# A fused retention, feed-forward and expert-attention kernel: order of the first pair's loads and scores, and of low parts and maxima in the last cycles

**Profile.** The page is one execution under the profiler, slowest core; times in us unless marked ns, Lnnn a source line. Parts: engine busy times, 40 slices in busy tenths (PEclk is TensorE's granted clock), DMA queues, the critical chain, the costliest instruction groups (busy, mean ns, idle before and its releaser), DMA issues.

```text
span 459.8 us, 7429 instructions
## 1 busy us (share of the span) xinstructions
PE 451.2 (98%) x2762; PEld 391.9 (85%) x2762; DVE 265.0 (58%) x595; ACT 149.0 (32%) x343; POOL 156.7 (34%) x194
## 2 busy tenths in 40 slices
PE   7999999999999999999999999999999999999997
PEld 6899988888888888888888888888999999998885
DVE  4555851385316388732264786143547888887854
ACT  2344431111112111111131111131435677777753
POOL 2664449999600000000003000000813156665650
PEclk9999999999999999999999999999999999999999
DMA  8987415444000000000033000000152444343214
GB/s 187 245 201 178 138 47 138 137 136 137 25 1 0 1 0 0 0 0 0 0 88 74 0 1 0 0 2 0 28 144 61 113 108 98 89 109 86 67 54 177
DMA packets 65759, 32.99 MB, mean 72 GB/s; under 512 B 47552, under 2 KB 61888, under 8 KB 65728
## 3 DMA queue, kind: packets, MB, share of 16 engines
q1 hardware_dynamic: 63360, 31.99, 27.0%
q10 hardware_dynamic: 2368, 0.59, 0.6%
HBM read 19.98 MB, written 3.15 MB: 50 GB/s over the span
## 4 chain that ended last, share of the span: by engine, by line
PE 91%; DVE 4%; DMA 1%; issue 1%; ACT 1%; SPq 0%; ACTq 0%; DVEq 0%
PE ps L744 28%; PE ps L753 28%; PE ps L829 6%; PE ps L882 4%; PE ps L800 3%; PE ps L848 3%; PE ps L863 3%; PE ps L906 3%; PE ps L638 3%; PE ps L651 2%; PE ps L658 2%; PE ps L628 2%; PE ps L685 1%; DVE a_low_lo L1496 1%; DVE a L1488 1%
## 5 line engine op out<-in xcount | busy, mean ns | idle before, releaser
L1338 DVE SCALAR_TENSOR_TENSOR h_t_lo<-ps,h_t_hi 128x512 fp32r<-128x512 f32 x48 | 33.2, 692 | 124.9 <-ACT h_t_hi L1047 124.9
L1047 ACT ACTIVATE h_t_hi<-ps 128x512 fp32r<-128x512 f32 x48 | 28.7, 598 | 215.8 <-PE ps L744 215.8
L744 PE MATMUL ps<-xn_t_hi,w_hi 128*128 128x512 f32 x192 | 74.9, 390 | 0.0
L744 PE MATMUL ps<-xn_t_lo,w_hi 128*128 128x512 f32 x192 | 74.9, 390 | 0.0
L744 PE MATMUL ps<-xn_t_hi,w_lo 128*128 128x512 f32 x192 | 74.8, 390 | 0.0
L753 PE MATMUL ps<-w_hi,h_t_lo 128*128 128x512 f32 x192 | 74.8, 390 | 0.0
L753 PE MATMUL ps<-w_hi,h_t_hi 128*128 128x512 f32 x192 | 74.8, 390 | 0.0
L753 PE MATMUL ps<-w_lo,h_t_hi 128*128 128x512 f32 x192 | 74.8, 390 | 0.0
L591 POOL TENSOR_SCALAR a<-a,inv_den,weight 128x768 f32<-128x768 f32 (+5 forms) x48 | 33.9, 716 | 52.1 <-DVE inv_den L1507 26.7
L744 PEld LDWEIGHTS ps<-xn_t_lo,w_hi 128*128 128x128 f32 x192 | 36.1, 188 | 7.9 <-DVE xn_t_lo L1298 0.5
L753 PEld LDWEIGHTS ps<-w_hi,h_t_lo 128*128 128x128 f32 x192 | 36.1, 188 | 7.5
(11 more groups left out here) (149 smaller groups left out, 882.3 us busy)
## 6 DMA issues: line engine op xcount, KB each, us to landing
raw_w<-in_moe_w_ch SPq DMA_DIRECT2D x32, 256.0 KB, 2.9
k_twice_hi<-pj_hi SPq DMA_DIRECT2D x32, 96.0 KB, 2.2
k_twice_lo<-pj_lo SPq DMA_DIRECT2D x32, 96.0 KB, 2.2
out_y<-out_sb SPq DMA_DIRECT2D x12, 256.0 KB, 2.0
raw_k<-in_k SPq DMA_DIRECT2D x7, 384.0 KB, 4.9
raw_q<-in_q SPq DMA_DIRECT2D x7, 384.0 KB, 5.4
raw_v<-in_v SPq DMA_DIRECT2D x7, 384.0 KB, 3.4
q_both<-pj_hi SPq DMA_DIRECT2D x16, 96.0 KB, 2.0
```

Source lines behind the costliest of these rows:

```text
L744: mm = pe.matmul(ps[:, f % 2, :], w1[a_][:, f, kk, :], xn_t[b_][:, kk, :], start=(kk == 0 and p_ == 0), stop=(kk == KT - 1 and p_ == 2))
L1047: act.activation(h_t["hi"][:, f % 2, :], ps[:, f % 2, :], ACT.Relu).then_inc(s_hhi, 1)
L1338: dve.scalar_tensor_tensor(h_t["lo"][:, f % 2, :], ps[:, f % 2, :], 0.0, f32(h_t["hi"][:, f % 2, :]), ALU.max, ALU.subtract).then_inc(s_hl ...
```

**Timings so far.**

| | before |
|---|---|
| measured, median of 3 runs | 461.71 us (461.52 to 463.03) |
| the profiled execution, its own time | 461.87 us |
| span of its profile | 459.8 us |
| PE busy | 451.2 us (98%) |
| DVE, ACT, POOL busy | 265.0, 149.0, 156.7 us |
| chain that ended last | PE 91%, DVE 4%, DMA 1%, issue 1%, ACT 1% |
| granted PE clock, 40 slices | 9 tenths or more in all |

**Task.**

```python
state = gamma * state + einsum('bhd,bhe->bhde', k[:, :, t], v[:, :, t])       # B=2, H=8, S=768, D=64
y[:, :, t] = scale * einsum('bhd,bhde->bhe', q[:, :, t], state)
...
xn = (x - mu) / sqrt(var + 1e-06) * g_ln
x = x + maximum(xn @ w_ch1, 0.0) @ w_ch2                                      # 512 -> 2048 -> 512
...
topk = argpartition(-(x @ w_gate), 2)[..., :2]                                # w = softmax of the two
for e in range(4):
    q, k, v = x @ wq[e], x @ wk[e], x @ wv[e]                                 # head dim 64
    a = softmax(where(causal, -1e9, q @ k.T / 8))
    out += (w of the tokens that chose e) * (a @ v @ wo[e])
```

**Change tried.**

1. The first pair's k, q and v are loaded in one piece for each head (six pieces, two in each tensor) over two queues (SP and ACT), in place of four pieces each of k and q and two of v. Both groups of scores stand ahead of the outer products on PE, and both masks ahead of the states on DVE; the transposes go k, k, q, q.
2. `values(3)` stands ahead of `project(0)`, on PE, ACT and DVE.
3. In attention cycle 0 the exponent of group 3 stands behind the high parts of group 1 on ACT.
4. In cycles 5 and 6 (fewer than two projections left; cycle 7 has no further maximum) the low parts of the cycle's third group stand ahead of `row_max(g + 4)` on DVE.
5. In the last cycle the first half of output NC + 3 moves behind the last `attend`.

```diff
@@ -205,8 +205,7 @@
         s_const = sem("s_const")
         s_tab, s_tab_rest = sem("s_tab"), sem("s_tab_rest")
         s_wraw, s_gcol = sem("s_wraw"), sem("s_gcol")
-        s_first = {n: [sem(f"s_first_{n}{g}") for g in range(2)] for n in "qk"}
-        s_first_v = sem("s_first_v")
+        s_first = {n: sem(f"s_first_{n}") for n in "qkv"}
         s_load = {n: [sem(f"s_load_{n}{m}") for m in range(RB)] for n in "qkv"}
         s_scaled = {n: sem(f"s_scaled_{n}") for n in "qk"}
 
@@ -286,12 +285,19 @@
         def part_of(g):
             return slice(G * g, G * g + G)
 
-        FIRST = (("k", 0), ("q", 0), ("k", 1), ("q", 1))
+        def t_order(n):
+
+            return (0, 2, 1, 3) if n == 0 else range(4)
+
+        def turns_before(n, g):
+
+            return 4 * n + (3 if n == 0 and g == 0 else 2 * g + 2)
+
 
         def wait_loaded(engine, n, which, g):
 
             if n == 0:
-                engine.wait_ge(s_first_v if which == "v" else s_first[which][g], 32)
+                engine.wait_ge(s_first[which], 32)
             else:
                 engine.wait_ge(s_load[which][n % RB], 16 * (n // RB + (n % RB > 0)))
 
@@ -459,11 +465,8 @@
                     sp.dma_start(f32(k_twice["lo"][j * D:(j + 1) * D, slot, cols]),
                                  f32(pj["lo"][D:2 * D, n % 2, :])).then_inc(s_spread[n % 2], 16)
 
-            for n, g in FIRST:
-                for j in range(1 if (n, g) in FIRST[0:2] else 2):
-                    sp.dma_start(raw[n][:, 0, j, part_of(g)], heads[n][0][:, j, part_of(g)]).then_inc(s_first[n][g], 16)
-                if (n, g) == FIRST[0]:
-                    sp.dma_start(decay[:, :, 0:1, :], tables[:, :, 0:1, :]).then_inc(s_tab, 16)
+            for n in "kqv":
+                sp.dma_start(raw[n][:, 0, 0], heads[n][0][:, 0]).then_inc(s_first[n], 16)
             sp.dma_start(decay[:, :, 1:HP, :], tables[:, :, 1:HP, :]).then_inc(s_tab_rest, 16)
             for it in range(1, NIT):
                 load_heads(it)
@@ -631,7 +634,7 @@
 
             def scores_of(it, g):
 
-                pe.wait_ge(s_turned, 4 * it + 2 * g + 2)
+                pe.wait_ge(s_turned, turns_before(it, g))
                 for c in range(G):
                     for j in range(2):
                         rows = slice(j * D, (j + 1) * D)
@@ -689,12 +692,11 @@
             pe.wait_ge(s_const, 2)
             for _ in range(18):
                 pe.transpose(ps[:, 5, 0:P], ident[:, :], ident[:, :])
-            for unit in range(4):
+            for unit in t_order(0):
                 turn(0, unit)
-                if unit == 1:
-                    scores_of(0, 0)
+            for g in range(2):
+                scores_of(0, g)
             key_values(0)
-            scores_of(0, 1)
             for g in range(2):
                 chunk_outputs(0, g)
             for unit in range(4):
@@ -928,7 +930,7 @@
                 if c < HALVES - 1:
                     scores(g + 4)
                 else:
-                    for o in (NC + 1, NC + 2, NC + 3):
+                    for o in (NC + 1, NC + 2):
                         output(o, (0,))
                 if len(fill) > 1:
                     project(fill[1], range(KT // 2))
@@ -949,8 +951,8 @@
             turn_last(2)
             turn_last(3)
             values(2)
+            values(3)
             project(0, range(KT))
-            values(3)
             project(1, range(KT))
             values(4)
             values(5)
@@ -971,7 +973,7 @@
             for o in (NC - 2, NC - 1):
                 output(o, (0, 1))
             attend(HALVES - 1)
-            for o in (NC + 4, NC + 5):
+            for o in (NC + 3, NC + 4, NC + 5):
                 output(o, (0,))
             for o in range(NC, 2 * NC):
                 output(o, (1,))
@@ -981,7 +983,7 @@
 
             def turned(n, unit):
                 which, g = T_UNITS[unit]
-                act.wait_ge(s_t, 4 * n + unit + 1)
+                act.wait_ge(s_t, 4 * n + list(t_order(n)).index(unit) + 1)
                 if n >= 2:
 
                     act.wait_ge(s_y, y_turn(n - 2, g) + 1)
@@ -1007,15 +1009,14 @@
                 act.activation(half_of(xn_t["hi"][:, kk], b), half_of(centred[:, kk], b), ACT.Copy,
                                scale=g_col[:, kk:kk + 1]).then_inc(s_xhi, 1)
 
-            for n, g in FIRST[0:2]:
-                act.dma_start(raw[n][:, 0, 1, part_of(g)], heads[n][0][:, 1, part_of(g)]).then_inc(s_first[n][g], 16)
+            act.dma_start(raw["k"][:, 0, 1], heads["k"][0][:, 1]).then_inc(s_first["k"], 16)
+            act.dma_start(decay[:, :, 0:1, :], tables[:, :, 0:1, :]).then_inc(s_tab, 16)
+            act.dma_start(raw["q"][:, 0, 1], heads["q"][0][:, 1]).then_inc(s_first["q"], 16)
             act.wait_ge(s_const, 2)
 
             act.activation(rvar[:, :], ident[:, 0:NT], ACT.Sqrt).then_inc(s_preload, 1)
-            act.wait_ge(s_first["q"][0], 32)
-            for j in range(2):
-                act.dma_start(raw["v"][:, 0, j], heads["v"][0][:, j]).then_inc(s_first_v, 16)
-            for unit in range(4):
+            act.dma_start(raw["v"][:, 0, 1], heads["v"][0][:, 1]).then_inc(s_first["v"], 16)
+            for unit in t_order(0):
                 turned(0, unit)
             for it in range(1, NIT):
                 if it == HP + 3:
@@ -1137,7 +1138,7 @@
                     a_t_hi(g, w)
                 if c > 0:
                     exponent(g + 2, 1)
-                if c <= HALVES - 3:
+                if 0 < c <= HALVES - 3:
                     exponent(g + 3, 0)
                 if len(fill) > 1:
                     project_hi(fill[0])
@@ -1145,7 +1146,7 @@
                     a_t_hi(g + 1, w)
                 if len(fill) == 1:
                     project_hi(fill[0])
-                if c == HALVES - 2:
+                if c in (0, HALVES - 2):
                     exponent(g + 3, 0)
                 if g + 3 < LAST:
                     exponent(g + 3, 1)
@@ -1175,8 +1176,8 @@
             last_hi(2)
             last_hi(3)
             values_hi(2)
+            values_hi(3)
             project_hi(0)
-            values_hi(3)
             project_hi(1)
             values_hi(4)
             values_hi(5)
@@ -1236,14 +1237,14 @@
 
             dve.memset(kv_bank(), 0.0).then_inc(s_zeros, 1)
             dve.wait_ge(s_tab, 16)
-            for g in range(2):
-                for n in "kq":
+            for n in "kq":
+                for g in range(2):
                     scale_rows(dve, 0, n, g)
             dve.wait_ge(s_preload, 1)
             dve.wait_ge(s_const, 4)
             apply_causal(0, 0)
+            apply_causal(0, 1)
             states(0)
-            apply_causal(0, 1)
 
             def normalise(n):
 
@@ -1545,11 +1546,14 @@
                     project_lo(fill[0])
                 elif len(fill) == 0:
                     output_out(2 * (c - (HALVES - 2)) + 1)
+                if len(fill) > 1:
+                    row_max(g + 4)
                 if g + 4 < LAST:
-                    row_max(g + 4)
                     sums(g + 3)
                 for w in range(2):
                     a_t_lo(g + 2, w)
+                if len(fill) < 2 and g + 4 < LAST:
+                    row_max(g + 4)
                 if len(fill) > 1:
                     project_lo(fill[1])
 
@@ -1560,8 +1564,8 @@
             last_lo(2)
             last_lo(3)
             values_lo(2)
+            values_lo(3)
             project_lo(0)
-            values_lo(3)
             project_lo(1)
             values_lo(4)
             values_lo(5)
```

**Effect.** New time over old: 0.9974, so close to no change.

The changed kernel takes 460.94 us (median of 15 runs, 460.46 to 462.48) beside 461.98 us for the kernel before (15 runs). The ratio is 0.9974, with a 95% interval of 0.9965 to 0.9984: faster by 1.2 us by the ratio and by 1.04 us by the medians, where 3.3 us were forecast.

What follows compares the result with a forecast made beforehand. PE was taken to bound the kernel, on 91% of the chain. Gains of 0.9 + 0.35 + 0.5 + 1.3 + 0.6 = 3.65 us, cut to 3.3 for later waits, gave 458.4 us, range 456.8 to 459.9 us.

Steps and rivals of the forecast that it cites:

- the low parts ahead of the next row maximum, in cycles 5 and 6: Cycles 5 and 6: `attend` no longer waits for low parts behind a row maximum; 0.4 and 0.9 us gained.
- strongest way to no gain: Larger first pieces land later, loads hold the pairs, delayed exponent and maxima hold up weights and transposes; ends at 461.6 us.
- The start: First pair: both scores and masks run while v lands, and v is issued earlier; 0.9 us gained.
- The first projection: At 329.13 us, behind a low part of the layer's result: a ready product fills PE's wait; 0.35 us gained.
- Cycle 0: Projection's high part at 360.70 us no longer stands behind the exponent of group 3; 0.5 us gained.
- The tail: PE idles about 0.9 us until the last low part; a half product of 0.7 us fills it; 0.6 us gained.
- waits that come next: Over the whole kernel: some of the summed 3.65 us is taken back by later waits, leaving 3.3 us.

**Why the prediction missed.**

The forecast was 458.4 us, 3.3 us faster; the measured 460.94 us lies above its range (456.8 to 459.9). The direction was right, and one step of five had the wrong sign.

**The main cause: the low parts ahead of the next row maximum, in cycles 5 and 6, cost 1.4 us in the traces.** The forecast gave them a gain of 1.3 us: `attend` starts 0.4 and 0.9 us earlier, and its 2.9 us give the delayed maxima time to catch up. With this order put back, and all else as changed, the kernel took 459.41 us, against 460.94 us (ratios 0.9948 and 0.9974, each to the kernel before that ran beside it, so 1.2 us); put alone into the kernel before, the order took it from 461.81 to 463.45 us.

The first half of the step held in kind: `attend` started 0.46 us earlier against its lead the first time (2.71 us, from 2.25) and 0.43 us the second time (2.08, from 1.65). The 0.9 us of the second place was not there to be won: in the kernel before PE stood still there for only 0.26 us, ahead of a first product that starts slower after a stop, as it stood 0.30 us in the first place.

The other half failed: the maxima did not catch up. On DVE the maximum that had started at 422.82 started at 422.17, though everything before it was 2.25 us early, so it came 1.6 us late against the rest. This late maximum, and the next one in cycle 6, reached PE in three ways:

- On ACT the work is in a fixed order: the exponent of this maximum, then a copy of an output product, then more exponents, then the copies of `attend`'s own result. The second half of `attend` writes the bank that this output copy empties. So PE started `attend` earlier and stopped in its middle, for 0.6 us the first time and 0.4 us the second; the lead fell by 0.63 and 0.48 us.
- PE then waited 0.5 us for a sum of `attend`'s result, whose copy stood on ACT behind the same exponents; the lead fell by 0.75 us.
- POOL weighted the late exponents late and came late with the next group too, so PE's third transposes of cycle 6 waited; the lead fell by 0.43 us.

Together that is 2.3 us lost against 0.9 us won. The forecast followed the maximum only to the work that needs the exponent, and there took the 2.9 us for enough; it did not follow it to the copies that merely stand behind the exponent. The weights and transposes it had named, as a part of its strongest way to no gain, and that part came true.

The trace agrees with what the Trainium skill says on "PSUM — Partial Sum Buffer" (section "Engine vs sequencer instructions"): the queues of ScalarE, VectorE and GpSimdE are strict first in, first out. ACT sat idle for 1.58 us, up to 423.03, before the late exponent; the output product was finished by 421.56, and its copy stood next behind that exponent.

The copy was tried by itself: with the copy ahead of the exponent and the maxima still late, the kernel took 460.03 us (ratio 0.9956), PE did not stop in `attend`, and of the 1.4 us in the traces about 0.4 was left. What was left came through the late weights and the late sum. These two were not moved by themselves, so they are read from the traces alone.

**The start** was mis-sized: 0.9 us forecast, 1.2 in the traces. The first pair's products waited for v (it landed at 9.29 us) and for a mask behind the states; after, PE waited last for q, landed at 6.77 us, and ran on from 8.53 us. The forecast held back because later pairs follow the loads, which were 0.6 us ahead of need. But the loads got faster: 175 GB/s in the first 6 us for 131 before, and 283 for 251 in the next 6. SP, the engine that issues most of the loads, issues the second pair's k at 3.15 us, not at 5.33, as it has four loads ahead of it and not eight. With this part alone the kernel took 460.73 us, for 461.81 without (1.3 us by the ratio). In the profiled executions of the four kernels with this start q landed between 6.50 and 7.12 us, so the gain of a single trace is sure only to some 0.3 us.

**The first projection** was slightly undersized: products that are ready now stand where PE had waited for a low part; 0.35 us forecast, 0.48 in the traces (the lead grows from 1.21 to 1.69 us).

**Cycle 0** held: the high part ahead of an exponent, 0.5 us forecast, 0.67 in the traces (1.69 to 2.36 us), of which 0.11 is lost again by the fifth `attend` (2.25 us).

**The tail** was oversized: a half output product moved behind the last `attend`, 0.6 us forecast, 0.17 in the traces. The forecast had PE idle for 0.9 us there. It was about 0.35: the 24 products from the end of `attend` took 6.13 us, where 27 take 6.49 after (0.24 each, so 24 need 5.77). And the half product had covered something where it stood: the last transposes, which wait for POOL's weights, now take 0.92 us for 0.76.

The first projection, cycle 0 and the tail were not run one by one. Together they are the difference between the kernel with all but the late maxima (ratio 0.9948) and the kernel with the start alone (0.9971): 1.1 us, against 1.2 us by the traces. The forecast allowed 0.35 us for waits that come next; behind the earlier starts of `attend` alone they took 2.3 us.

**What to carry to other kernels.**

When an instruction moves back on one engine, list everything that stands behind its consumer in the consumer's queue, not only what needs its data: here half of the harm came through a copy that was ready and had the wrong neighbour, and a third through the next copies in the same queue. A step that is gained by reordering inside a tight cycle should be followed once around all engines until the next wait of the bound engine. And idle time between two rows of the chain is no hole to fill before the bound engine's own timeline shows that it is idle there.

**What the hardware showed that was not expected.**

The same bytes loaded faster at first when the first pair came in fewer and larger pieces: 175 GB/s for 131 in the first 6 us, and the share in which the DMA engines were busy rose from 0.60 to 0.80 in that stretch. In the third 6 us it was 226 GB/s for 265. The view by stretches, two rows of the kernel before and then two of the kernel after (clock, DMA share and GB/s stand last):

```profile
0.00:6.00 6.00, 4.42 (x24) 4.09 (x24) 2.11 (x4) 1.61 (x3) 2.25 (x11) 1.00 0.60 131
6.00:12.00 6.00, 4.33 (x64) 3.46 (x62) 3.20 (x9) 1.62 (x4) 0.83 (x2) 1.00 1.13 251
0.00:6.00 6.00, 4.26 (x21) 3.89 (x21) 1.62 (x3) 1.49 (x2) 2.25 (x11) 1.00 0.80 175
6.00:12.00 6.00, 5.05 (x74) 4.08 (x75) 3.34 (x7) 1.92 (x4) 2.68 (x4) 1.00 1.25 283
```

Each of these first loads took the issuing engine some 0.45 to 0.65 us, and SP had eight ahead of the second pair before and four after. Fewer issues and larger pieces were not taken apart, so which of them filled the queues sooner is left open.
